# The last outputs of the attention, copied and stored behind the barrier between the two halves of a fused kernel

### Which function is being tuned?

```python
# attention: B, H, S, D = 4, 8, 768, 48
a_re_n, a_im_n = a_re * scale, a_im * scale       # scale = min(|a|, 0.999) / (|a| + 1e-6)
for t in range(S):
    S_re, S_im = ar * S_re - ai * S_im + k_t v_t^T, ar * S_im + ai * S_re
    y[:, :, t] = q_t @ S_re
x = y.transpose(0, 2, 1, 3).reshape(3072, 384)
# gated product: w_a, w_b [384, 1536], w_out [1536, 384]
x = ((x @ w_a) * (x @ w_b)) @ w_out
# experts: w_gate [384, 8], w1 [8, 384, 1024], w2 [8, 1024, 384]
e = argmax(x @ w_gate); g = softmax(x @ w_gate)[e]
out = g * (relu(x @ w1[e]) @ w2[e])
```

### What was edited?

In the last stage ScalarE no longer copies the second half of unit 15's outputs, and SyncE no longer stores that unit. Both are done as the first work of their engines in the second block: ScalarE copies y_ps[1] to y_sb1 (y_last), and SyncE waits for that copy and issues the two stores, ahead of its loads of the constants. The copy of the first half stays in front of the barrier.

```diff
--- before.py
+++ after.py
@@ -271,7 +271,8 @@
                     if live(t + 1):
                         sp.wait_ge(s["y_filled"], 2 * (t - 1) + 2)
                         load_v(t + 1)
-                    store_y(t - 1)
+                    if t <= LAST:
+                        store_y(t - 1)
                 if live(t + 4):
                     sp.wait_ge(s["half_done"], t + 3)
                     load_a(t + 4)
@@ -519,7 +520,7 @@
                 if live(t):
                     blocks_out(t, LEVELS, 1)
                 if live(t - 1):
-                    for hf in both:
+                    for hf in both if t <= LAST else (0,):
                         outputs_out(t - 1, hf)
                 if live(t + 2):
                     reciprocals(t + 2)
@@ -1029,10 +1030,10 @@
                     pe.wait_ge(s["turn_out"], turn_outs[fill_no["q", t + 1, 3]])
                     scores(t + 1, 0, (1,))
 
-    return s
-
-
-def experts(nc, sems, arena, places, early, earlier, wg, w1, w2, tri, ident, consts, x_d, xs_d, out):
+    return s, y_ps[1]
+
+
+def experts(nc, sems, arena, places, early, earlier, y_last, y_half, wg, w1, w2, tri, ident, consts, x_d, xs_d, out):
     meta_d = nc.dram_tensor("meta_scratch", [NE * NTOK, 2], F32).ap()
     ctx = ExitStack()
     with ctx:
@@ -1095,6 +1096,7 @@
             h_filled hh_done h_split mm2_done y_out sp_passed pool_passed
             last_low total_done first_rows0 first_rows1 first_rows2 first_filled first_high first_low""".split()
         s = {n: sem("e_" + n) for n in names}
+        y_filled, y_stored = earlier["y_filled"], earlier["y_out"]
         s.update({n: earlier[n] for n in "w_high w_low xin_in0 xin_in1 tr_filled xh_done xl_done x_out0 x_out1 zeros_out".split()})
 
         FREE = 2
@@ -1131,6 +1133,10 @@
             def load_x(T):
                 row = S + T * TW
                 sp.dma_start(xin[T % 2][:, :, :], x_flat[row:row + TW].rearrange("(c p) d -> p c d", p=P)).then_inc(s[f"xin_in{T % 2}"], 16)
+            sp.wait_ge(y_stored, 2 * UNITS)
+            for h in range(2):
+                sp.dma_start(x_d[NB].rearrange("(c t) d -> t c d", t=CH)[:, :, (NH - 2 + h) * DH:(NH - 1 + h) * DH],
+                             y_last[CH * h:CH * h + CH]).then_inc(s["x_out1"], 16)
             sp.dma_start(idn[:, :], ident).then_inc(s["m_const"], 16)
             sp.dma_start(cst[:, :], consts).then_inc(s["m_const"], 16)
             sp.dma_start(tris[:, :, :], tri).then_inc(s["m_const"], 16)
@@ -1209,6 +1215,8 @@
         @block.scalar
         def _(act):
             act.sem_inc(s["y_out"], 1)
+            act.wait_ge(y_filled, 2 * UNITS)
+            act.copy(y_last[:, 6:12, :].rearrange("p c d -> p (c d)"), y_half[:, 0:6 * DH]).then_inc(y_stored, 1)
             def x_high(T, k, bank):
                 act.wait_ge(s["tr_filled"], T * KD + k + 1)
                 act.copy(xh[T % 2][:, k, :], bank[:, 0:TW]).then_inc(s["xh_done"], 1)
@@ -1694,8 +1702,8 @@
         WH = keep("WH", [P, WPC, WCH], F32R)
         early = keep("early", [P, 2 * KD * FE], F32R)
         y_last = keep("y_sb1", [P, NCH, DH])
-        earlier = attention(nc, sems, arena, arena2, WL, WH, early, y_last, weights_in, [d["w_a"], d["w_b"], d["w_out"]], d["q"], d["k"], d["v"], d["a_re"], d["a_im"], d["masks"], d["order"], x_d, xs_d)
-        experts(nc, sems, arena, (WL, WH, hh, hl, xeh, xel, w2h, w2l, xe, ys), early, earlier, d["w_gate"], d["w1"], d["w2"], d["order"], d["ident"], d["consts"], x_d, xs_d, out)
+        earlier, y_half = attention(nc, sems, arena, arena2, WL, WH, early, y_last, weights_in, [d["w_a"], d["w_b"], d["w_out"]], d["q"], d["k"], d["v"], d["a_re"], d["a_im"], d["masks"], d["order"], x_d, xs_d)
+        experts(nc, sems, arena, (WL, WH, hh, hl, xeh, xel, w2h, w2l, xe, ys), early, earlier, y_last, y_half, d["w_gate"], d["w1"], d["w2"], d["order"], d["ident"], d["consts"], x_d, xs_d, out)
```

### What did one profiled run look like?

How to read it: one execution, slowest core, us unless ns; L and a number is a source line. 1 busy time by engine, 2 the same in 40 slices (tenths; PEclk the granted TensorE clock), 3 DMA queues, 4 the chain that set the end, 5 groups by cost and what they waited for, 6 DMA issues and landing times.

```text
span 1326.3 us, 29322 instructions
## 1 busy us (share of the span) xinstructions
PE 1258.2 (95%) x12322; PEld 1099.8 (83%) x12322; DVE 708.9 (53%) x1032; ACT 658.0 (50%) x1236; POOL 177.4 (13%) x163
## 2 busy tenths in 40 slices
PE   6899999999999998999999999999999899999996
PEld 5888888888888887888888888888888799999996
DVE  6899999999999987411112111111123434444442
ACT  8888888788888856122222222212222434444442
POOL 1000000000000000121231422314134111111111
PEclk9999999999999999999999999999999999999998
DMA  7125566655555435300020010000002233434343
GB/s 137 38 56 151 160 175 196 183 153 150 161 163 156 126 100 199 134 0 24 1 48 1 14 35 1 24 1 18 7 1 84 75 120 132 140 138 135 135 140 116
DMA packets 198691, 126.87 MB, mean 96 GB/s; under 512 B 159388, under 2 KB 178627, under 8 KB 198576
## 3 DMA queue, kind: packets, MB, share of 16 engines
q1 hardware_dynamic: 192656, 115.43, 29.7%
q0 software_dynamic: 4352, 9.47, 2.0%
q10 hardware_dynamic: 1568, 0.30, 0.1%
HBM read 73.04 MB, written 53.70 MB: 96 GB/s over the span
## 4 chain that ended last, share of the span: by engine, by line
PE 56%; DMA 1%; issue 1%; POOL 1%; SPq 0%; DVE 0%; POOLq 0%; ACT 0%; ACTq 0%
PE m_x L1538 12%; PE m_a L1524 11%; PE m_b L1524 11%; PE e_y L1662 10%; PE e_h L1650 9%; PE m_tr L1559 1%; PE e_tr L1620 1%; DMA meta_scratch<-meta,pos 1%; DMA xe<-xs_scratch 1%; PE m_tr L1545 0%; PE m_tr L1552 0%; PE m_a L1559 0%; DMA xs_scratch<-x2s,pos 0%; POOL xs_scratch L1319 0%; POOL meta_scratch L1324 0%
## 5 line engine op out<-in xcount | busy, mean ns | idle before, releaser
L1431 DVE TENSOR_TENSOR pr<-asb,m_b 128x512 f32<-128x512 f32 x72 | 49.5, 687 | 351.6 <-ACT asb L1243 351.6
L1243 ACT COPY asb<-m_a 128x512 f32<-128x512 f32 x72 | 42.2, 586 | 355.4 <-PE m_b L1524 355.4
L884 PE MATMUL score<-QK 96*64 96x32 f32 x5376 | 181.0, 223 | 12.0 <-DVE QK L663 5.3
L884 PEld LDWEIGHTS score<-QK 96*64 96x64 f32 x5376 | 169.1, 138 | 26.3 <-DVE QK L663 10.0
L663 DVE TENSOR_TENSOR QK<-QK,E 96x1536 f32<-96x1536 f32 x80 | 140.5, 1756 | 4.1 <-PE score L884 4.1
L1331 POOL TENSOR_TENSOR pl<-pr,ph 128x512 fp32r<-128x512 f32 x71 | 91.4, 1288 | 340.2 <-ACT ph L1249 340.2
L1494 DVE SCALAR_TENSOR_TENSOR hl<-e_h,hh 128x512 fp32r<-128x512 f32 x64 | 44.2, 691 | 148.1 <-ACT hh L1286 148.1
L1650 PE MATMUL e_h<-xeh,early 128*128 128x512 f32 x384 | 119.9, 390 | 0.2 <-DVE xel L1485 0.2
L842 PE MATMUL turn<-msk,arena 128*96 128x128 f32 x576 | 85.4, 283 | 22.8 <-ACT QK L386 10.7
L842 PEld LDWEIGHTS turn<-msk,arena 128*96 128x96 f32 x576 | 56.3, 126 | 41.2 <-ACT QK L386 17.4
L1538 PE MATMUL m_x<-ph,WH 128*128 128x512 f32 x216 | 89.9, 416 | 0.6 <-POOL pl L1331 0.6
(11 more groups left out here) (247 smaller groups left out, 2877.3 us busy)
## 6 DMA issues: line engine op xcount, KB each, us to landing
xs_scratch<-zeros SPq DMA_DIRECT2D x12, 3072.0 KB, 11.3
raw<-w SPq DMA_DIRECT2D x19, 1536.0 KB, 6.7
xe<-xs_scratch SPq DMA_DIRECT2D x8, 768.0 KB, 6.4
arena<-a_re SPq DMA_DIRECT2D x32, 144.0 KB, 2.9
arena<-k SPq DMA_DIRECT2D x32, 144.0 KB, 2.8
arena<-q SPq DMA_DIRECT2D x32, 144.0 KB, 3.0
vB<-v SPq DMA_DIRECT2D x64, 72.0 KB, 2.7
x_scratch<-y_sb SPq DMA_DIRECT2D x32, 144.0 KB, 2.9
```

Of the source, the lines that this page charges most:

```text
L884: last = pe.matmul(score[n % 2][CH * g:CH * g + CH, a * HALF:(a + 1) * HALF], KT[i][0:R2, h, c * CH:(c + 1) * CH], x, start=True, stop=True)
L1243: act.copy(asb[:, n % 2, :], ap_[n % 2][:, 0:TW]).then_inc(s["a_out"], 1)
L1431: dve.tensor_tensor(pr[:, n % 2, :], asb[:, n % 2, :], bp_[n % 2][:, 0:TW], ALU.mult).then_inc(s["prod_done"], 1)
```

### How long did it take before?

| what | us |
|---|---|
| median of three runs | 1327.91 |
| lowest and highest run | 1326.36, 1329.21 |
| the profiled execution, its own time | 1328.2 |
| its span in the trace | 1326.3 |
| TensorE busy (95% of the span) | 1258.2 |
| VectorE busy (53%) | 708.9 |
| ScalarE busy (50%) | 658.0 |
| barrier between the two blocks, from the span's start | about 529 |

### Faster or slower?

The kernel needs nearly the same time, 0.28% less.

| | before | after |
|---|---|---|
| median, us (12 runs each) | 1327.99 | 1324.57 |
| lowest and highest run, us | 1326.36, 1332.38 | 1321.81, 1330.07 |
| the profiled execution, its own time, us | 1328.2 | 1326.8 |
| its span in the trace, us | 1326.3 | 1324.9 |
| TensorE's idle time at the barrier, us | 2.58 | 0.47 |

The ratio of after to before is 0.9972, with a 95% interval from 0.9961 to 0.9983. Of 1327.99 us that is a gain of 3.7 us, between 2.3 and 5.2 us. The ratio is not the quotient of the two medians; these alone differ by 3.4 us.

What follows compares the result with a forecast made beforehand. The prediction took TensorE to bound the kernel from its first product behind the barrier: 1.7 us from an earlier start plus 1.6 us from the clock make 3.3 us, so 1327.9 - 3.3 = 1324.6 us, range 1322.6 to 1327.2.

Steps and rivals of the forecast that it cites:

- the first term: At the barrier: copy and two store issues leave the path, so the first product starts 1.7 us sooner.
- the second: First products behind the barrier: less idle time keeps TensorE's clock up, returning about 1.6 of 1.87 us lost.
- TensorE bounds the kernel behind the barrier: From its first product behind the barrier only TensorE sets the time, so any earlier start shortens the run.
- The copy and the issues leave the path to the barrier: Before the barrier: ScalarE's 0.40 us copy and SyncE's 1.27 us issues no longer delay it; TensorE arrives last.
- The barrier costs 0.85 us after the last arrival: At the barrier: the first product still follows the last arrival by 0.85 us, starting near 527.91, 1.7 us sooner.
- The moved work costs nothing: Behind the barrier: 0.4 us on ScalarE and 1.27 us on SyncE delay only things needed much later.
- way to a slower kernel: New block: stores delay a wait, or a clock fall moves later; net loss some 2 us, 1330 us; slower: chance 0.04.
- The clock stays up behind the barrier: First two groups of nine matmuls: with idle time near 0.85 us, about 1.6 of 1.87 us lost comes back.
- The named rival, that the clock falls all the same: First products behind the barrier: the clock drops anyway, leaving only 1.7 us gain, 1326.2 us; no chance of its own given.

### Why the prediction of 1324.6 us came out, and where its steps were off

The main cause of the measured gain is that TensorE no longer waits at the barrier for SyncE to issue the last two stores and for ScalarE to copy the last half. In the traces its idle time there fell from 2.58 to 0.47 us, and repeated at exactly these values in a second trace of each kernel. Shortening that idle time also keeps TensorE's clock up in its first products in most traces, which is worth 1.6 us where it happens. The two terms together are 2.1 + 1.6 = 3.7 us, and the runs measured 3.7 us (2.3 to 5.2). That the medians lie within 0.1 us of the forecast is luck: the first term was 0.4 us too small, the second does not come in every execution, and low stretches elsewhere move single executions of the changed kernel over 8 us.

**TensorE bounds the kernel behind the barrier, so an earlier first product comes off the end.** Right. In the changed kernel's trace the third group of nine products is 2.29 us ahead of before, and the routing of the last tile, 481 us later, 2.31 us. The lead of 2.3 us is the 2.11 us of idle time and 0.2 us by which the last outputs ended earlier in that execution.

**The copy and the issues leave the path to the barrier.** Right. With only the stores moved, TensorE's idle time was 0.89 us, with the copy moved as well 0.47 us. Of the 2.11 us, 1.69 us belong to the stores and 0.42 us to the copy, by these traces.

**The barrier costs 0.85 us after the last arrival, so 1.7 us are saved.** This step missed. 0.85 us was the distance from the end of SyncE's issues to the first product, with SyncE the last to arrive. With TensorE as the last to arrive the distance is 0.47 us, and 0.45 us from the end of ScalarE's copy where that came last. The term was mis-sized: 2.11 us, not 1.7.

**The moved work costs nothing.** Right. The lead does not shrink between the barrier and the routing of the last tile, over which both traces have four other stretches at the low clock, though SyncE issues its loads of constants behind the two stores and the two issues, beside the first products, held it for 2.46 us in that trace instead of 1.27 us. That the stores delay a wait in the new block, one half of the forecast's way to a slower kernel, did not happen.

**The clock stays up behind the barrier, which gives back about 1.6 us.** The mechanism was right, and so was its size where it acted, but it did not act in every execution. Of the 1.87 us that were reckoned as lost, 0.28 us are no loss to the clock: at full clock the first group of nine still takes 2.32 us where the later ones take 2.04. In the three traces in which TensorE idled 2.57 or 2.58 us at the barrier, a stretch at the 1.2 GHz level followed in the first products, and the first two groups of nine took 5.95 to 5.97 us together. In the five traces with 0.47 to 0.89 us of idle time, none began behind the barrier, and four of the five took 4.34 to 4.36 us: 1.6 us less. In the fifth, the first trace of the changed kernel, a low stretch began ahead of the barrier, after TensorE had idled 1.82 us in front of the last outputs, and ran on into the products: 6.00 us, nothing given back. Why it ran on, when the stretch after the same idle time in the kernel before ended with the outputs, is open. That the idle time at the barrier is the cause was tested by itself, in one trace of each kernel: with the copy, the stores and the barrier left where they were and TensorE merely kept busy for 2.05 us of the wait, the first product started no sooner, and the two groups took 4.36 instead of 5.97 us (in both kernels spare matmuls also filled the wait ahead of the last outputs). In the Trainium skill, the page "TensorE: Matmul & The Clock Gate", section "What's actually happening", names the throttled clock as the default state, from which activity releases the engine; this pair of traces agrees, as spare matmuls without any use kept the granted clock at 1.00.

**The named rival, that the clock falls all the same, for 1326.2 us.** The clock was low in the first products in one of the four traces with the change or with its stores alone, and up in three. In that one the stretch began in front of the barrier, as the rival had it; that execution took 1326.8 us.

**The way to a slower kernel, that a fall of the clock moves to a later stretch.** Something of the kind stood in the first trace: around the routing of the last tile, before the first expert's products, the clock was low for longer (some 6.8 us, against some 3.4 us before), and the lead shrank from 2.31 to 1.03 us there. It was not enough to turn the sign. Whether the change makes this more likely is open: all traces with the change or its stores alone have the longer stretch there, but so have the three later traces of the kernel before with and without spare matmuls, and no run isolates it.

What also stays open is how often the clock stays up behind the barrier in executions that were only timed. The interval of the gain, from 2.3 to 5.2 us, starts so near the 2.1 us of the idle time that it does not prove a clock term by itself. The mean granted clock of each timed run says more. On one chip, 24 runs with the change (12 of them with 13 spare matmuls ahead of the last outputs) had a mean clock of 0.9877 and a mean span of 1323.2 us, and 35 runs of the kernel before 0.9853 and 1328.1 us. With one straight line of span against clock for both kernels, an estimate from these runs, some 2.1 us of the difference (1.0 to 3.3) goes with the clock and some 2.9 us (2.3 to 3.4) stands at equal clock. So both terms show in the timed runs, but a mean over the whole span does not say where the clock was up. Keeping TensorE busy at the barrier gave 1.61 us in the trace, but the timed ratios with and without that (0.9987 and 0.9988, with intervals of some 0.0012 to 0.0014 to either side) are too wide to show it.

### What carries over to other kernels?

At a barrier, list what each engine still does between the bottleneck engine's last instruction and its own arrival, DMA issues included, and move behind the barrier whatever no one needs at once: two store issues and one small copy were 2.1 us of waiting here. Price the barrier by the engine that will arrive last after the change, not by the one that did before. Add what the idle time does to TensorE's clock as a term of its own, and do not read it from one trace: a low stretch can come or stay away in the same kernel.

### What did the runs show that had not been expected?

- The distance from the last arrival to TensorE's first product depends on which engine comes last: 0.85 us after SyncE's issues ended, 0.47 us after TensorE's last output, 0.45 us after ScalarE's copy.
- The same kernel's trace can differ by a whole low stretch. With the change, the first two groups took 6.00 us in one trace and 4.36 us in the next, at the same 0.47 us of idle time. The runs of the changed kernel spread from 1321.81 to 1330.07 us. The Trainium skill's page "TensorE: Matmul & The Clock Gate", section "What you observe", reports for the rise of the clock at the start of steady matmuls that it shifts from run to run; the traces here show more than a shift, as a whole stretch is there in one and absent in the other.
- Low stretches of about 3.4 us also stand in the gated product, where TensorE is busy throughout, and begin at the end of the 24 small products (8 columns each) that route a tile, that is, that choose the expert of each token. Not every routing has one. From the third group of products to the routing of the last tile TensorE took 479.8 to 479.9 us in the three traces with three such stretches, 481.3 to 481.5 us in the four with four, and 482.9 us in the one with five: some 1.5 us for each. The kernels with the change or its stores alone had four, three, three and three, the others four, four, four and five. Whether the change makes them rarer, or that is chance, no run isolates; it could be part of the measured gain.
- Ahead of the last outputs TensorE idled 1.82 us in the first trace of either kernel and 1.83 us in the second trace of the kernel before, and a low clock followed in all three, within the last outputs. In the second trace of the change and in that with the stores alone it idled 1.37 and 1.38 us there, and none followed: the last outputs took 3.3 us instead of 4.4 us in the kernel before. This is a gain of its own that no term of the forecast holds. Why the idle time differs between executions of one kernel was not followed up.
